# A routed two-layer expert stage on one core: row halves for the low rests, a folded third tile of w2, and another queue order for turned tiles

**Profiler page.** The page is one execution under the profiler, slowest core; times in us unless marked ns, Lnnn a source line. Parts: engine busy times, 40 slices in busy tenths (PEclk is TensorE's granted clock), DMA queues, the critical chain, the costliest instruction groups (busy, mean ns, idle before and its releaser), DMA issues.

```text
span 927.4 us, 16639 instructions
## 1 busy us (share of the span) xinstructions
PE 811.5 (88%) x5858; PEld 754.2 (81%) x5858; DVE 612.4 (66%) x1756; ACT 287.4 (31%) x538; POOL 168.8 (18%) x195
## 2 busy tenths in 40 slices
PE   1999999214699899989998999999899989999995
PEld 0999998213589888988898899889888989989995
DVE  7788898677657766785677657766766683364221
ACT  4444441302233422341234124312522342243221
POOL 6666565171000110010011001100110011011001
PEclk9999999555989999999999999999999999999998
DMA  4866661603202200220032004101300120050000
GB/s 113 251 212 207 212 200 37 204 0 115 74 22 84 85 22 1 63 84 21 0 100 68 0 0 132 35 1 44 102 21 0 63 83 22 1 146 23 1 1 21
DMA packets 51624, 66.63 MB, mean 72 GB/s; under 512 B 6376, under 2 KB 42232, under 8 KB 51576
## 3 DMA queue, kind: packets, MB, share of 16 engines
q1 hardware_dynamic: 37352, 50.31, 17.6%
q0 software_dynamic: 2368, 7.88, 3.0%
q10 hardware_dynamic: 11856, 7.87, 2.8%
HBM read 57.88 MB, written 8.16 MB: 71 GB/s over the span
## 4 chain that ended last, share of the span: by engine, by line
PE 50%; DVE 18%; ACT 4%; DMA 4%; issue 3%; POOL 2%; DVEq 0%; ACTq 0%; POOLq 0%
PE psA L897 20%; PE acc L920 11%; PE psB L897 9%; PE acc L947 7%; DMA xg<-xs_dram,idx_g 4%; DVE at_slot L1293 3%; DVE cmp L1155 2%; DVE ab L1375 2%; POOL xg L852 2%; ACT ab_hi L1120 2%; DVE ab_lo L1379 1%; PE psT L978 1%; PE psT L959 1%; ACT a_sb L1127 1%; PE psT L967 1%
## 5 line engine op out<-in xcount | busy, mean ns | idle before, releaser
L897 PE MATMUL psA<-x_hi,wa 128*128 128x384 f32 x480 | 138.5, 354 | 0.5 <-DVE x_lo L1400 0.4
L897 PE MATMUL psB<-x_hi,wb 128*128 128x384 f32 x480 | 132.0, 339 | 0.0
L852 POOL DMA_INDIRECT xg<-xs_dram,idx_g x24 | 25.1, 1045 | 462.2 <-DVE idx_g L1307 457.3
L1127 ACT COPY a_sb<-psA 128x384 f32<-128x384 f32 x96 | 46.0, 479 | 180.7 <-PE psB L897 180.7
L897 PE MATMUL psA<-x_lo,wa 128*128 128x384 f32 x288 | 98.0, 340 | 0.0
L897 PE MATMUL psB<-x_lo,wb 128*128 128x384 f32 x288 | 96.5, 335 | 0.0
L1375 DVE TENSOR_TENSOR ab<-a_sb,psB 128x384 f32<-128x384 f32 x96 | 53.0, 552 | 64.9 <-ACT a_sb L1127 64.0
L947 PE MATMUL acc<-wo_hi,ab_hi 128*128 128x320 f32 x288 | 93.1, 323 | 1.0 <-DVE ab_lo L1379 1.0
L947 PE MATMUL acc<-wo_hi,ab_lo 128*128 128x320 f32 x288 | 90.0, 313 | 0.0
L947 PE MATMUL acc<-wo_lo,ab_hi 128*128 128x320 f32 x288 | 90.0, 312 | 0.0
L897 PEld LDWEIGHTS psA<-x_hi,wa 128*128 128x128 f32 x480 | 85.3, 193 | 4.1 <-DVE x_lo L1400 2.1
(11 more groups left out here) (236 smaller groups left out, 1741.9 us busy)
## 6 DMA issues: line engine op xcount, KB each, us to landing
w_raw<-in_w_dram SPq DMA_DIRECT2D x32, 320.0 KB, 3.2
w_raw<-in_w_dram SPq DMA_DIRECT2D x32, 256.0 KB, 3.0
toks<-in_tok_dram SPq DMA_DIRECT2D x24, 324.0 KB, 3.5
qks<-in_qk_dram SPq DMA_DIRECT2D x48, 160.0 KB
w_raw<-in_w_dram SPq DMA_DIRECT2D x64, 64.0 KB, 2.8
gate<-in_tok_dram SPq DMA_DIRECT2D x6, 640.0 KB, 5.9
xs_dram<-y ACTq DMA_DIRECT2D x24, 160.0 KB, 3.3
qst<-in_qk_dram ACTq DMA_DIRECT2D x48, 60.0 KB
```

The source lines that it names most:

```text
L852: pool.indirect_dma_start(out=xg[:, t, 0:DM], out_offset=None, in_=xrows, in_offset=bass.IndirectOffsetOnAxis(ap=idx_g[:, t:t + 1], axis=0 ...
L897: last = pe.matmul(ps, w, x, start=(n == 0), stop=(n == len(steps) - 1))
L1127: act.copy(a_sb[g % 2][:, :], psA[g % 2][:, 0:CAP]).then_inc(sm["a_copied"], 1)
```

**Timings so far.**

| what | value |
|---|---|
| median of 3 runs | 934.4 us (932.12 to 934.41) |
| the profiled execution's own time | 929.12 us |
| its span in the profile | 927.4 us |
| PE busy | 811.5 us, 88% |
| DVE busy | 612.4 us, 66% |
| ACT busy | 287.4 us, 31% |
| mean granted clock of TensorE | 0.948 |

**Task.**

```python
def _moe_ref(x, w_gate, w1, w2) -> np.ndarray:
    N, D = x.shape
    E = w_gate.shape[1]
    cap = N // E
    logits = x @ w_gate
    flat = logits.flatten()
    order = np.argsort(-flat)
    assigned = -np.ones(N, dtype=np.int64)
    counts = np.zeros(E, dtype=np.int64)
    for idx in order:
        tok, e = (int(idx) // E, int(idx) % E)
        if assigned[tok] >= 0 or counts[e] >= cap:
            continue
        assigned[tok] = e
        counts[e] += 1
        if (assigned >= 0).all():
            break
    out = np.zeros((N, D), dtype=np.float32)
    for e in range(E):
        mask = assigned == e
        h = np.maximum(x[mask] @ w1[e], 0.0)
        out[mask] = h @ w2[e]
    return out.astype(np.float32)

def _moe2_ref(x, w_a, w_b, w_out) -> np.ndarray:
    a = x @ w_a
    b = x @ w_b
    return (a * b @ w_out).astype(np.float32)

def reference(**kwargs):
    moe_kwargs = {k[4:]: kwargs[k] for k in kwargs if k.startswith('moe_')}
    moe2_kwargs = {k[5:]: kwargs[k] for k in kwargs if k.startswith('moe2_')}
    attn_kwargs = {k: kwargs[k] for k in kwargs if not k.startswith(('moe_', 'moe2_'))}
    attn_out = _attn_ref(**attn_kwargs)
    B, H, S, D = attn_out.shape
    x = np.ascontiguousarray(attn_out.transpose(0, 2, 1, 3)).reshape(B * S, H * D)
    x = _moe_ref(x=x, **moe_kwargs)
    return _moe2_ref(x=x, **moe2_kwargs)
```

**Change tried.** It has three parts. (1) In `pair`, w_b's third tile has its halves exchanged (low rows above high rows), and x_lo of the third tile is multiplied with the 64 high rows alone: rows 0 to 63 for w_a, rows 64 to 127 for w_b, one behind the other at the end of the pair. (2) In `down`, the third tile of w2_hi has 64 high columns beside the 64 low columns of the same features. One matmul of it with h_hi gives high x high in PSUM rows 0 to 63 and low x high in rows 64 to 127, and one of its high columns with h_lo adds to rows 0 to 63. At the end of `down` ScalarE copies the two halves exchanged into x2_turn, VectorE adds, ScalarE takes the high part and VectorE the low part. w2_lo has two tiles in place of two and a half, and ScalarE's copy of the last 64 columns goes. (3) On ScalarE and VectorE the steps for the turned tiles stand elsewhere: `widen` one tile in each of groups 8, 9 and 10, `columns` and `low` of tile 0 and of tile 2 earlier in their queues.

```diff
--- before.py
+++ after.py
@@ -666,6 +666,7 @@
 SPLIT_EARLY = {0: 1, 2: 2, 4: 3}
 WO_EARLY = 6
 SPLIT_AT = {6: 0, 7: 1, 9: 2, 10: 3}
+LOW_ROWS = (slice(HALF, P), slice(0, HALF))
 NG = 3
 GJ = TILES // NG
 GI = GJ * 16
@@ -710,7 +711,7 @@
     w1_lo = [sb(f"w1_lo{n}", [P, 2, FQ * P], F32R) for n in range(Q)]
 
     w2_hi = [sb(f"w2_hi{n}", [P, FQ, DM + 64], F32R) for n in range(Q)]
-    w2_lo = [sb(f"w2_lo{n}", [P, FQ, DM + 64], F32R) for n in range(Q)]
+    w2_lo = [sb(f"w2_lo{n}", [P, FQ, 2 * P], F32R) for n in range(Q)]
     idx_g = sb("idx_g", [P, T], U32)
     idx_s = sb("idx_s", [P, T], U32)
     xg = sb("xg", [P, T, DM + 64])
@@ -724,6 +725,7 @@
     ab_lo = [sb(f"ab_lo{n}", [P, CAP], F32R) for n in range(2)]
     o_sb = sb("o_sb", [P, T, DM])
 
+    x2_turn, x2_sum = a_sb[1], ab[1]
     GQ = GT // Q
     wo_raw = [x.rearrange("p t d -> p (t d)")[:, 0:GQ * DM].rearrange("p (g d) -> p g d", g=GQ)
               for x in (xg[:, :, :], o_sb[:, :, :])]
@@ -795,7 +797,7 @@
     names = """up_done h_hi_ready h_ready down_done x2_hi_ready x2_ready ab_mm a_copied ab_done ab_hi_ready ab_ready
     out_done o_copied t_done x1_hi_ready x1_ready idx_g_ready idx_s_ready scattered xg_wide w_hi_done w_lo_done w_split
     wo_hi_done wo_split made counted spread given_ready given_sum v_step cmp_ready full_ready
-    wa_in wb_in wab_hi wab_lo member_ready ranked x2_mm out_mm slots_ready slots_mm expert_known grouped parts_ready""".split()
+    wa_in wb_in wab_hi wab_lo member_ready ranked x2_mm x2_turned x2_folded out_mm slots_ready slots_mm expert_known grouped parts_ready""".split()
     sm = {n: sem(n) for n in names}
     raw_in = [sem(f"raw_in{n}") for n in range(2)]
     wo_in = [sem(f"wo_in{n}") for n in range(2)]
@@ -855,7 +857,8 @@
 
         for i in range(2):
             pool.wait_ge(sm["wab_hi"], i + 1)
-            pool.tensor_tensor(second[i][64:P, 2, :], wab_raw[64:P, i, 2, :], f32(second[i][64:P, 2, :]), ALU.subtract).then_inc(sm["wab_lo"], 1)
+            rows_ = LOW_ROWS[i]
+            pool.tensor_tensor(second[i][rows_, 2, :], wab_raw[rows_, i, 2, :], f32(second[i][rows_, 2, :]), ALU.subtract).then_inc(sm["wab_lo"], 1)
         pool.wait_ge(sm["wab_lo"], 2)
         for q in range(Q):
             cols_ = slice(q * GQ * P, (q + 1) * GQ * P)
@@ -889,12 +892,13 @@
         def wide(ps, hi, lo, mixed, x_hi, x_lo, arrival=None, between=None):
 
             steps = [(j, w(j), x[:, j, :]) for j in range(2) for w, x in ((hi, x_hi), (lo, x_hi), (hi, x_lo))]
-            steps += [(2, mixed, x_hi[:, 2, :]), (2, mixed, x_lo[:, 2, :])]
+            if mixed is not None:
+                steps += [(2, mixed, x_hi[:, 2, :]), (2, mixed, x_lo[:, 2, :])]
             for n, (j, w, x) in enumerate(steps):
-                if arrival is not None and n in (0, 3, 6):
+                if arrival is not None and n in (0, 3):
 
                     pe.wait_ge(sm["x2_ready"], arrival + j + 1)
-                last = pe.matmul(ps, w, x, start=(n == 0), stop=(n == len(steps) - 1))
+                last = pe.matmul(ps, w, x, start=(n == 0), stop=(mixed is not None and n == len(steps) - 1))
                 if between is not None and n == 2:
                     between()
             return last
@@ -916,9 +920,17 @@
                 if f == 0:
                     at_least(pe, sm["o_copied"], T * k if isinstance(k, int) and k == 0 else T * (k - 1) + m + 1)
                 c = slice(m * P, (m + 1) * P)
-                for j, (w, x) in enumerate(((w2_hi, h_hi), (w2_lo, h_hi), (w2_hi, h_lo))):
-                    last = pe.matmul(acc[m][:, 0:CAP], w[q][:, f % FQ, c], x[n][:, :],
-                                     start=(f == 0 and j == 0), stop=(f == FT - 1 and j == 2))
+                if m < 2:
+                    for j, (w, x) in enumerate(((w2_hi, h_hi), (w2_lo, h_hi), (w2_hi, h_lo))):
+                        last = pe.matmul(acc[m][:, 0:CAP], w[q][:, f % FQ, c], x[n][:, :],
+                                         start=(f == 0 and j == 0), stop=(f == FT - 1 and j == 2))
+                else:
+                    low = lambda: pe.matmul(acc[m][0:HALF, 0:CAP], w2_hi[q][:, f % FQ, 2 * P:DM], h_lo[n][:, :], start=False, stop=False)
+                    if f == FT - 1:
+                        low()
+                    last = pe.matmul(acc[m][:, 0:CAP], w2_hi[q][:, f % FQ, c], h_hi[n][:, :], start=(f == 0), stop=(f == FT - 1))
+                    if f < FT - 1:
+                        last = low()
                 if f == FT - 1:
                     last.then_inc(sm["x2_mm"], 1)
                 if between is not None and m == 0:
@@ -932,8 +944,14 @@
             at_least(pe, sm["ab_done"], k * GT + g - 1)
             c = slice(g * P, (g + 1) * P)
             for ps, w, between in ((psA, wa, between_a), (psB, wb, between_b)):
-                last = wide(ps[g % 2][:, 0:CAP], lambda j: w[:, j, c], lambda j: w[:, 3 + j, c], w[:, 2, c], x2_hi, x2_lo,
-                            3 * k if g == 0 and w is wa else None, between)
+                wide(ps[g % 2][:, 0:CAP], lambda j: w[:, j, c], lambda j: w[:, 3 + j, c], None, x2_hi, x2_lo,
+                     3 * k if g == 0 and w is wa else None, between)
+            if g == 0:
+                pe.wait_ge(sm["x2_ready"], 3 * k + 3)
+            for ps, w in ((psA, wa), (psB, wb)):
+                pe.matmul(ps[g % 2][:, 0:CAP], w[:, 2, c], x2_hi[:, 2, :], start=False, stop=False)
+            for ps, w, rows in ((psA, wa, slice(0, HALF)), (psB, wb, slice(HALF, P))):
+                last = pe.matmul(ps[g % 2][:, 0:CAP], w[rows, 2, c], x2_lo[rows, 2, :], start=False, stop=True)
             last.then_inc(sm["ab_mm"], 1)
 
         def project(k, g):
@@ -1063,7 +1081,6 @@
                 act.wait_ge(sm["x2_mm"], 3 * k)
             act.copy(w1_hi[q][:, :, :], w1_raw[n][:, :, :]).then_inc(sm["w_hi_done"], 1)
             act.copy(w2_hi[q][:, :, 0:DM], w2_raw[n][:, :, :]).then_inc(sm["w_hi_done"], 1)
-            act.copy(w2_hi[q][:, :, DM:], w2_raw[n][:, :, DM - 64:]).then_inc(sm["w_hi_done"], 1)
 
         def high_out(q):
             act.wait_ge(wo_in[q % 2], 16 * (q // 2 + 1))
@@ -1108,9 +1125,14 @@
                     high_parts(0, SPLIT_EARLY[f])
                 if early and f == WO_EARLY:
                     high_out(0)
-            for m in range(3):
+            for m in range(2):
                 act.wait_ge(sm["x2_mm"], 3 * k + m + 1)
                 act.copy(x2_hi[:, m, :], acc[m][:, 0:CAP]).then_inc(sm["x2_hi_ready"], 1)
+            act.wait_ge(sm["x2_mm"], 3 * k + 3)
+            act.copy(x2_turn[0:HALF, :], acc[2][HALF:P, 0:CAP]).then_inc(sm["x2_turned"], 1)
+            act.copy(x2_turn[HALF:P, :], acc[2][0:HALF, 0:CAP]).then_inc(sm["x2_turned"], 1)
+            act.wait_ge(sm["x2_folded"], k + 1)
+            act.copy(x2_hi[:, 2, :], x2_sum[:, :]).then_inc(sm["x2_hi_ready"], 1)
 
             def ab_high(g):
                 act.wait_ge(sm["ab_done"], k * GT + g + 1)
@@ -1124,20 +1146,21 @@
                 at_least(act, sm["ab_done"], k * GT + g - 1)
                 if early and g == 0:
                     act.wait_ge(sm["wab_lo"], 2 + 2 * Q)
+                if beside and g == GT - 1:
+                    columns(k + 1, T - 1)
                 act.copy(a_sb[g % 2][:, :], psA[g % 2][:, 0:CAP]).then_inc(sm["a_copied"], 1)
 
-                if beside and g > 9:
-                    columns(k + 1, g - 9)
+                if beside and g == GT - 2:
+                    columns(k + 1, T - 2)
                 ab_high(g)
+                if beside and 8 <= g < 8 + T:
+                    widen(k + 1, g - 8)
+                if beside and g == 9:
+                    columns(k + 1, 0)
                 if early and g < Q - 1:
                     high_out(g + 1)
                 if beside and g in SPLIT_AT:
                     high_parts(k + 1, SPLIT_AT[g])
-                if beside and g == 8:
-                    for t in range(T):
-                        widen(k + 1, t)
-                if beside and g == 9:
-                    columns(k + 1, 0)
         for k in range(E):
             turn(k, "search" if k < E - 2 else "rest" if k == E - 2 else None)
         copy_out(E - 1)
@@ -1309,15 +1332,15 @@
 
         def low_parts(k, q):
             n = q % 2
-            dve.wait_ge(sm["w_hi_done"], 3 * (k * Q + q) + 3)
+            dve.wait_ge(sm["w_hi_done"], 2 * (k * Q + q) + 2)
             dve.tensor_tensor(w1_lo[q][:, :, :], w1_raw[n][:, 0:2, :], f32(w1_hi[q][:, 0:2, :]), ALU.subtract
                               ).then_inc(sm["w_lo_done"], 1)
             dve.tensor_tensor(w1_hi[q][64:P, 2, :], w1_raw[n][64:P, 2, :], f32(w1_hi[q][64:P, 2, :]), ALU.subtract
                               ).then_inc(sm["w_lo_done"], 1)
-            dve.tensor_tensor(w2_lo[q][:, :, 0:DM], w2_raw[n][:, :, :], f32(w2_hi[q][:, :, 0:DM]), ALU.subtract
+            dve.tensor_tensor(w2_lo[q][:, :, :], w2_raw[n][:, :, 0:2 * P], f32(w2_hi[q][:, :, 0:2 * P]), ALU.subtract
```

(17 more changed lines are left out.)

**Estimate beforehand.** The prediction took TensorE as the bound from the expert stage on. Its terms, -12 - 12 - 12 + 7 = -29 us against 934 us, gave 905 us, with a range from 894 to 918 us.

**After the run.** New time over old: 0.9895, so faster.

The changed kernel took 924.3 us (median of 4 runs, 923.19 to 926.42) against 934.4 us (4 runs, 932.12 to 935.9); the ratio is 0.9895 with a 95% interval from 0.9874 to 0.9916. It is about 1% faster, by 10 us; the forecast was 905 us, with 918 us as the upper end of its range.

What follows compares the result with a forecast made beforehand.

Steps and rivals of the forecast that it cites:

- fold of w2's third tile: In `down`: two matmuls in place of three save 12 us, late steps at its end cost 7 us.
- new places of the turned tiles' steps: On ScalarE and VectorE: some 12 us of TensorE's 17.3 us of waits for turned tiles' low part come back.
- x_lo's third tile on opposite row halves: In `pair`: the second of two half matmuls hides, 18 us over 96 pairs, counted as 12 us for possible shape changes.
- the attention's scores: Evidence for overlap in `pair`: sixteen 128-column matmuls on row halves took 1.16 us, sixteen 96-column ones on all rows 1.95 us.
- strongest case against itself: Whole kernel 949 us: no overlap in `pair`, changes +17 us, stalls after `down` +16 us, turned tiles return only 6 us.
- The fold's saving: In `down`: w2's third tile takes two matmuls in place of three, 64 times at 0.188 us, 12 us less.
- Its stall: End of `down`: five chained steps delay the search, 1 us in six turns, 0.5 us in two, 7 us together.
- The other two turns: End of `down` in the two turns without the search's delayed step: 0.5 us of stall in each.

**Why the prediction was wrong.**

The prediction summed four terms to -29 us and gave 905 us. Measured were -10 us. Undoing the parts one after the other sizes the terms (the kernel before took 934.2 to 934.4 us each time it was timed with them):

| part | forecast | measured | how |
|---|---|---|---|
| fold of w2's third tile: matmuls saved, minus stalls | -12 + 7 = -5 us | -7 us (interval 2.5 to 7.5 us less) | 934.3 to 927.3 us with the fold alone |
| new places of the turned tiles' steps in ScalarE's and VectorE's queues | -12 us | -15 us | 927.3 to 912.1 us, full rows in both |
| x_lo's third tile on opposite row halves | -12 us | +12 us | 912.1 to 924.3 us |

**The step that failed is the row halves of x_lo, and it is the main cause of the missing gain.** The prediction said that the second of two half matmuls (the low rest of x's third tile times 64 rows of w_a, then of w_b) would hide, worth 18 us, and took off 6 us for the changes between full and half array. The halves do hide: they start at the same time. But with the two rests over all 128 rows again, everything else as changed, the kernel took 912.1 us instead of 924.3 us. In a group without small matmuls behind the pair of products, the stretch from w_b's high matmul to the projection's second matmul is 0.89 us with halves and 0.66 us with two full matmuls. The halves in it are worth one full matmul less, about 0.17 us, so the two changes of shape cost about 0.17 + 0.23 = 0.40 us, six times the 0.06 us a pair (6 us over 96) that the prediction had left for them. In other groups they cost less: over all 96 pairs the 12 us lost and some 16 us of matmuls saved (96 x 0.17) make about 0.3 us a pair. A kernel with the couple of halves issued twice settles where the cost sits: the second couple added 0.19 us a pair (17.9 us in all), the price of one full matmul, and no further loss.

What happens at a change is seen at the weight loads. Among full matmuls the next load runs beside the matmul ahead and starts 0.17 us before its own matmul. Into the halves the load path stood idle for 0.25 us and out of them for 0.18 us, and the load started with its own matmul. The Trainium skill, TensorEngine Tiling (Array Packing), Key Properties, says that a change of the tiling mode, as against a change of tile within a mode, drains TensorE; the trace agrees, with gaps at both changes and none between two couples of the same shape. The Trainium skill's TensorE: Matmul & The Clock Gate, Part 3, has row-tiled matmuls of small contraction run concurrently; the trace agrees, as both halves start within 0.01 us.

**The evidence was read too far.** The prediction drew on the attention's scores: sixteen matmuls of 40 rows each, side by side in couples, in 1.16 us. The rate there is real, but it is a run of sixteen in one shape, eight couples, in which a change at its end is paid once. Its price stood in the same trace: the first couple started 0.21 us after the last full matmul and the second 0.21 us after the first, where full matmuls and later couples both followed in 0.11 us, so the way in alone cost about 0.19 us. A couple by itself pays the way in and out for two matmuls. What had to be compared was the number of matmuls between two changes. The prediction's strongest case against itself named this risk, at 0.18 us a pair or +17 us for the changes with no overlap; what came was full overlap and about 0.40 us for the changes.

**The fold's saving was sized right.** With two matmuls in place of three for w2's third tile, the last two tiles' matmuls of a round went from 1.13 to 0.95 us, 11.5 us in 64 rounds.

**Its stall was sized about right.** Forecast was 1 us in each of the six turns that search for the next tokens, because VectorE reaches the search's step `full` only behind the add and subtract that fold the third tile; the trace shows 0.90 us and a wait that grew from 4.5 to 9.8 us. With `full` ahead of the fold the kernel took 919.0 instead of 924.3 us, so the cause is shown. The other two turns were forecast at 0.5 us each. Each now waits 0.39 us for x2's first low part, where it waited 0.2 us, and 0.21 us for the third, so 0.4 us each were added.

**The order of the queues gave more than forecast.** The steps that take turned tiles out of PSUM stand earlier on ScalarE and VectorE. 12 us of TensorE's 17.3 us of waiting for a turned tile were expected back; 15 us came, with full rows. By the traces 14.1 us of them lie between a turn's eleventh group and the next turn's first. Part of it is clock. Before, TensorE waited 2.61 us for the turned tile at 490 us and then ran its projection in steps of 0.267 us in place of 0.147:

```profile
492.89 0.87 PE L886 MATMUL psT<-identf,xg 128*128 128x128 f32 x3 [2.61 <-DVE x_lo L1331]
```

One stretch of 10 us in the kernel before, then in the changed one (us from the start, busy times, granted clock, DMA share, GB/s):

```profile
490.00:500.00 10.00, 7.39 (x40) 7.11 (x39) 7.87 (x19) 5.77 (x13) 0.00 (x0) 0.83 0.20 62
```
```profile
490.00:500.00 10.00, 9.80 (x59) 8.42 (x58) 8.67 (x20) 5.76 (x13) 0.00 (x0) 1.00 0.18 53
```

A granted clock of 0.83 over 10 us is 3.4 us at the lower of the two levels, 1.2 GHz in place of 2.4, and costs at most 1.7 us. Such a stretch followed four of the seven waits, at 317, 493, 580 and 668 us, and not the other three (2.26, 2.34 and 2.44 us long); the four cost up to 7 us by this estimate, and with the waits gone there is none between 260 and 910 us. The prediction read the wait and not the clock behind it. Two other waits take part of it back: with full rows TensorE waits 5.7 us for the last turned tile where it waited 2.8 us, and 8.1 us for the first comparisons of the search where it waited 5.4, as VectorE now comes to them later.

**The parts are not independent.** The order of the queues is worth 15 us with full rows and 7 us with halves (931.6 to 924.3 us); the halves cost 12 us with the new queues and 4 to 5 us with the old ones (927.3 to 931.6 us, and 934.3 to 939.8 us without the fold). Pairs that take longer also give VectorE more time, so with the old queues the wait for the turned tile was 8.6 us with halves and 15.9 us without. So the cost of the halves shows only in part as long as there is such a wait for them to hide. How the 15 us divide between wait and clock is inferred from the traces and not shown by a run.

**What to carry to other kernels.**

Count the matmuls between two changes of the array's shape, and price the changes before the overlap. Here two changes cost up to 0.40 us and one couple of row halves saves 0.17 us, so by this estimate it takes three couples between changes to gain; no experiment had more than two. A rate read from a run of sixteen does not hold for a run of two. When a chain of small steps is put into an in-order queue, move what another engine needs soon ahead of it, and judge each part of a change with the others in place, as a longer stage can hide a wait that a shorter one shows.

**What the hardware showed beyond that.**

Where a small bf16 matmul stood directly behind the halves, they cost 0.07 us a group more than full rows, against 0.21 to 0.23 us where the projection followed directly. The trace with full rows shows part of the reason: behind a small matmul the projection's second matmul starts late in any case, 0.24 us after the first and not 0.14. The fold's matmul with 64 weight columns over all 128 rows, in contrast, took its place among those with 128 columns at the usual 0.17 to 0.18 us on either side: the narrower output cost no change.
